# Attention's steps in another sequence on three engines

**Trace summary.** The page is one execution under the profiler, slowest core; times in us unless marked ns, Lnnn a source line. Parts: engine busy times, 40 slices in busy tenths (PEclk is TensorE's granted clock), DMA queues, the critical chain, the costliest instruction groups (busy, mean ns, idle before and its releaser), DMA issues.

```text
span 788.7 us, 13924 instructions
## 1 busy us (share of the span) xinstructions
PE 768.4 (97%) x5590; PEld 601.8 (76%) x5590; DVE 403.1 (51%) x752; ACT 310.1 (39%) x676; POOL 211.8 (27%) x126
## 2 busy tenths in 40 slices
PE   7999999999998999999999999999999999999998
PEld 3566666666665678888888888888888888889997
DVE  4778778778778553543633034713035622039206
ACT  2677777777776543224201112112122112132213
POOL 4699988888950000000001000001000010000000
PEclk9899999999999999999999999999999999999999
DMA  6778686776671653255002340011530020400630
GB/s 184 139 188 212 166 209 169 167 210 167 178 181 46 179 199 106 83 212 134 0 1 107 108 136 24 0 40 81 178 76 1 1 107 27 160 1 1 251 123 28
DMA packets 70736, 90.35 MB, mean 115 GB/s; under 512 B 24080, under 2 KB 52624, under 8 KB 67856
## 3 DMA queue, kind: packets, MB, share of 16 engines
q1 hardware_dynamic: 70240, 88.86, 39.6%
q10 hardware_dynamic: 432, 0.59, 0.2%
HBM read 62.53 MB, written 13.63 MB: 97 GB/s over the span
## 4 chain that ended last, share of the span: by engine, by line
PE 86%; DMA 4%; DVE 4%; issue 2%; POOL 2%; ACT 2%; SPq 1%; ACTq 0%; DVEq 0%; POOLq 0%
PE ps_out L794 9%; PE ps_y L868 8%; PE ps_y L869 8%; PE ps_y L870 8%; PE ps_h L869 8%; PE ps_h L868 8%; PE ps_h L870 8%; PE ps_scores L736 6%; PE ps_ring L868 4%; PE ps_ring L869 4%; PE ps_ring L870 4%; PE ps_turn L763 3%; PE ps_scores L738 2%; DMA moved<-parts 2%; DVE neg_max L1149 1%
## 5 line engine op out<-in xcount | busy, mean ns | idle before, releaser
L1232 DVE SCALAR_TENSOR_TENSOR h_lo<-ps_h,h_hi 128x512 fp32r<-128x512 f32 (+1 forms) x80 | 51.0, 638 | 287.7 <-ACT h_hi L1056 287.7
L1056 ACT ACTIVATE h_hi<-ps_h 128x512 fp32r<-128x512 f32 (+1 forms) x80 | 44.5, 556 | 299.0 <-PE ps_h L870 298.9
L1149 DVE TENSOR_REDUCE neg_max<-ps_scores 128x1 f32<-128x576 f32 (+1 forms) x160 | 119.8, 751 | 46.1 <-PE ps_scores L738 38.8
L989 ACT ACTIVATE probs<-ps_scores,neg_max 128x576 f32<-128x576 f32 (+1 forms) x160 | 118.6, 741 | 60.3 <-DVE neg_max L1149 59.0
L868 PE MATMUL ps_y<-h_hi,w_hi 128*128 128x512 f32 (+1 forms) x320 | 119.0, 372 | 1.3 <-DVE h_lo L1232 1.3
L868 PE MATMUL ps_h<-normed_hi,w_hi 128*128 128x512 f32 (+1 forms) x320 | 119.8, 374 | 0.0
L869 PE MATMUL ps_h<-normed_lo,w_hi 128*128 128x512 f32 (+1 forms) x320 | 119.2, 373 | 0.0
L870 PE MATMUL ps_h<-normed_hi,w_lo 128*128 128x512 f32 (+1 forms) x320 | 119.2, 373 | 0.0
L870 PE MATMUL ps_y<-h_hi,w_lo 128*128 128x512 f32 (+1 forms) x320 | 118.3, 370 | 0.0
L869 PE MATMUL ps_y<-h_lo,w_hi 128*128 128x512 f32 (+1 forms) x320 | 118.3, 370 | 0.0
L671 POOL TENSOR_TENSOR rstd<-moments,eps 128x1 f32<-128x1 f32 x18 | 4.3, 239 | 404.7 <-DVE moments L1184 403.5
(11 more groups left out here) (145 smaller groups left out, 1344.2 us busy)
## 6 DMA issues: line engine op xcount, KB each, us to landing
moved<-parts SPq DMA_DIRECT2D x28, 432.0 KB, 5.7
raw<-in_qk SPq DMA_DIRECT2D x15, 576.0 KB, 6.8
swapped<-in_qk SPq DMA_DIRECT2D x60, 144.0 KB, 5.3
spare<-in_w_ch SPq DMA_DIRECT2D x16, 512.0 KB, 4.4
v_main<-in_v SPq DMA_DIRECT2D x32, 128.0 KB, 2.5
x_scratch<-tokens SPq DMA_DIRECT2D x16, 256.0 KB, 2.3
wx_hi<-wo_hi_scratch SPq DMA_DIRECT2D x4, 1024.0 KB, 4.7
wx_lo<-wo_lo_scratch SPq DMA_DIRECT2D x4, 1024.0 KB, 6.8
```

The lines of the kernel that those rows point to most:

```text
L989: act.activation(p[0:rows, h, :].rearrange("p (c n) -> p c n", c=2), ps_scores[h][0:rows, :, 0:NC], ACT.Exp, bias=neg_max[0:rows, par, t, ...
L1056: act.activation(h_hi[:, f % 2, 0:CHS[c]], ps_h[f % 2][:, 0:CHS[c]], ACT.Relu).then_inc(h_hi_ready, 1)
L1149: dve.tensor_reduce(neg_max[0:rows, pair % 2, t, h:h + 1], ps_scores[h][0:rows, :, 0:NC], AX.XY, ALU.max, negate=True).then_inc(max_ready, 1)
L1232: dve.scalar_tensor_tensor(out=h_lo[:, f % 2, 0:CHS[c]], in0=ps_h[f % 2][:, 0:CHS[c]], scalar=0.0, in1=h_hi[:, f % 2, 0:CHS[c]].bitcast(F3 ...
```

**Starting point.**

| | before |
|---|---|
| median of three runs | 787.07 us |
| the profiled execution, its own time | 790.48 us |
| span of its trace | 788.7 us |
| TensorE busy | 768.4 us (97%) |
| VectorE busy | 403.1 us (51%) |
| ScalarE busy | 310.1 us (39%) |
| GpSimd busy | 211.8 us (27%) |
| maxima (L1149), 160 | 119.8 us, 751 ns each |
| exponentials (L989), 160 | 118.6 us, 741 ns each |

**Computes.**

```python
q_rot, k_rot = rotate(q), rotate(k)
scores = scale * np.matmul(q_rot, k_rot.transpose(0, 1, 3, 2))
scores = scores - np.max(scores, axis=-1, keepdims=True)
attn = np.exp(scores)
attn = attn / (np.sum(attn, axis=-1, keepdims=True) + 1e-09)
attn_out = np.matmul(attn, v)                       # 4 x 8 x 576 x 64
...
ch = np.maximum(xn @ w_ch1, 0.0) @ w_ch2            # layer norm gives xn
x = x + ch
return gate * (x @ w_val) @ w_out                   # gate: sigmoid of a causal convolution of x
```

**Change tried.** The three lists are replaced; nothing else is. On TensorE, of a pair's first value steps one instead of two stands behind its last scores, and two others stand ahead of the next pair's first scores; the turning of tile 3 moves from ahead of the next pair's scores to between the first scores of head 0 and head 1; value steps 3 and 4 are parted. On ScalarE the copies of tiles 4 and 1 change places with an exponential, and the last exponential is listed in its own pair. On VectorE the copies behind tiles 3, 4 and 1 move, and the second token step goes behind the last maximum.

```diff
 PE_ORDER = [
-    ("last turn", ALL, 3), ("scores", 0, 0), ("last values", 0, 2), ("scores", 1, 0), ("last turn", ALL, 4),
-    ("scores", 0, 1), ("last values", 0, 3), ("last values", 0, 4), ("scores", 1, 1), ("turn", ALL, 0),
-    ("scores", 0, 2), ("last values", 1, 0), ("last values", 1, 1), ("last values", 1, 2), ("scores", 1, 2),
-    ("turn", ALL, 1), ("scores", 0, 3), ("last values", 1, 3), ("last values", 1, 4), ("scores", 1, 3),
-    ("turn", ALL, 2), ("scores", 0, 4), ("last tokens", ALL, 0), ("scores", 1, 4),
-    ("values", 0, 0), ("values", 0, 1),
+    ("last values", 0, 1), ("last values", 0, 2), ("scores", 0, 0), ("last turn", ALL, 3), ("scores", 1, 0),
+    ("last values", 0, 3), ("last turn", ALL, 4), ("scores", 0, 1), ("last values", 0, 4), ("scores", 1, 1),
+    ("turn", ALL, 0), ("scores", 0, 2), ("last values", 1, 0), ("last values", 1, 1), ("last values", 1, 2),
+    ("scores", 1, 2), ("turn", ALL, 1), ("scores", 0, 3), ("last values", 1, 3), ("last values", 1, 4),
+    ("scores", 1, 3), ("turn", ALL, 2), ("scores", 0, 4), ("last tokens", 0, 0), ("scores", 1, 4), ("values", 0, 0),
 ]
 ACT_ORDER = [
-    ("last exps", 1, 4), ("last turn", LOW, 3), ("exps", 0, 0), ("last turn", LOW, 4), ("exps", 1, 0), ("exps", 0, 1),
-    ("last out", 0, 0), ("turn", LOW, 0), ("exps", 1, 1), ("exps", 0, 2), ("last sums", 0, 0), ("exps", 1, 2),
-    ("turn", LOW, 1), ("last out", 1, 0), ("exps", 0, 3), ("exps", 1, 3), ("turn", LOW, 2), ("exps", 0, 4),
+    ("last turn", LOW, 3), ("exps", 0, 0), ("exps", 1, 0), ("last turn", LOW, 4), ("exps", 0, 1), ("last out", 0, 0),
+    ("turn", LOW, 0), ("exps", 1, 1), ("exps", 0, 2), ("last sums", 0, 0), ("turn", LOW, 1), ("exps", 1, 2),
+    ("last out", 1, 0), ("exps", 0, 3), ("exps", 1, 3), ("turn", LOW, 2), ("exps", 0, 4), ("exps", 1, 4),
 ]
 DVE_ORDER = [
-    ("scores", 0, 0), ("last turn", HIGH, 3), ("scores", 1, 0), ("last turn", TAILS, 4), ("scores", 0, 1),
-    ("scores", 1, 1), ("turn", HIGH, 0), ("scores", 0, 2), ("turn", TAILS, 0), ("scores", 1, 2), ("turn", HIGH, 1),
-    ("turn", TAILS, 1), ("scores", 0, 3), ("scores", 1, 3), ("turn", TAILS, 2), ("turn", HIGH, 2),
-    ("last tokens", 0, 0), ("scores", 0, 4), ("last tokens", 1, 0), ("scores", 1, 4), ("turn", TAILS, 3),
+    ("scores", 0, 0), ("last turn", TAILS, 3), ("scores", 1, 0), ("last turn", HIGH, 3), ("scores", 0, 1),
+    ("last turn", TAILS, 4), ("scores", 1, 1), ("turn", HIGH, 0), ("scores", 0, 2), ("turn", TAILS, 0),
+    ("scores", 1, 2), ("scores", 0, 3), ("turn", TAILS, 1), ("turn", HIGH, 1), ("scores", 1, 3), ("turn", TAILS, 2),
+    ("turn", HIGH, 2), ("last tokens", 0, 0), ("scores", 0, 4), ("scores", 1, 4), ("last tokens", 1, 0),
 ]
```

**Outcome.** About level: a run takes 0.45% more time than it did.

The kernel with the change takes 790.44 us, the median of 14 runs (788.43 to 791.97); the kernel before, in 14 runs beside it, took 786.33 us. The ratio is 1.0045 with a 95% interval of 1.0032 to 1.0059: a small slowdown, where a small gain was forecast.

The account below looks back on a forecast made before the run. TensorE was taken to bound the attention, with about 3.5 us of visible idle time to win. Saving 0.1 us in each of sixteen pairs gave 787.07 - 1.6 = 785.5 us, range 780.5 to 791 us.

Parts of the forecast that it names:

- TensorE sets the pace, and little can be won: Attention: TensorE busy 59.12 of 60 us; only part of about 3.5 us idle over sixteen pairs can be won back.
- The sequences of VectorE and ScalarE follow TensorE more closely: In each pair, maxima ahead of evictions save about 0.1 us, 1.6 us over sixteen pairs.
- the loop of scores, maximum and exponential: Attention: the path that can make TensorE wait before next scores into the same bank, at least 1.51 us plus hops.
- the forecast's way to a slower kernel: Head 0's second-to-third scores: 1.7 us gap falls 0.3 us short per pair, 4.8 us, 792 us; slower by over 0.5%: 0.22.
- The last pair gives back 0.5 us at most: End of the last pair: turning starts one value step later, losing about 0.5 us at most.

**Why the prediction was wrong.**

The prediction was 785.5 us, a gain of about 1.6 us against 787.07; measured were 790.44 us against 786.33, a ratio of 1.0045 (1.0032 to 1.0059). It lies inside the range that was given (780.5 to 791 us), but on the other side of the kernel before: a loss in place of a gain.

**The main cause** is one exchange in VectorE's list: the maximum of head 0, tile 3, was put ahead of the two copies of tile 1 out of PSUM, which changed places as well. Made alone in the kernel before, it gave 789.47 us (ratio 1.0031, 1.0013 to 1.0048) and a pair of 14.97 us instead of 14.83. Taken back alone in the change, it gave 788.07 us and a pair of 14.80 us instead of 14.94. The mechanism is in the timeline: the large one of the two copies (HIGH) ends 0.2 us too late for TensorE to turn tile 2 into the same bank, so that turning starts 0.70 us instead of 0.50 us after the start of the scores ahead of it; VectorE's copies of tile 2 and its token step (the scaling of finished tokens) follow, and the next value product, which needs the token step, comes 0.14 us late (3.21 us instead of 3.07). With the large copy alone put ahead of the maximum the pair took 14.81 us, although the small copy (TAILS) stayed behind: the turning needs both, but it is the large copy behind the maximum that comes too late. The median did not fall with the pair there (790.26 us, where about 788 us was expected), so this last step rests on the traces. In eleven pairs between the start and the end of the attention this exchange alone cost 1.55 us in the traces, and the whole change 1.23 us; for all 14 pairs behind the first two, 14 x 0.14 = 2.0 us is an estimate.

Point by point:

- *TensorE sets the pace, and little can be won.* Right. With three spots put back (VectorE's exchange, one of a copy and an exponential on ScalarE, and the place of two late scalings) and the whole new sequence of TensorE kept, the kernel took 786.23 us (ratio 0.9996, 0.9979 to 1.0012), and a pair 14.82 us, for 14.83 before.
- *The sequences of VectorE and ScalarE follow TensorE more closely, maxima ahead of evictions, which saves 0.1 us in a pair.* This step failed, in its sign. ScalarE did wait less for maxima (13.0 us from 60 to 300 us instead of 24.7), but those waits cost nothing: the exponential of head 0, tile 3, stands behind the copy of the value products' result, so head 0's scores of tile 4, which need that exponential, start 1.30 us behind those of head 1, tile 3, before and after. What the earlier maximum pushed back, a copy that frees a bank, was on TensorE's path. The prediction followed the loop of scores, maximum and exponential only; the loop of turning, copy and next turning was left out.
- *TensorE's other work between head 0's second and third scores shrinks to 1.7 us and may fall short of the maximum and exponential between them; this was the forecast's way to a slower kernel.* Nearly right as a size, and not the cause. It became 1.81 us (136.93 to 138.74 us), and the exponential, with the read of its sum, ended 0.08 us ahead of the scores. So it is now just covered, but the boundary as a whole cost nothing: from the pair's first value product to the end of head 0's third scores it took 7.39 us instead of 7.42. The value products in one group of three saved 0.20 us (1.60 us instead of 1.16 + 0.64), and the parted pair of them gave 0.15 us back (0.63 + 0.64 instead of 1.12).
- *The last pair gives back 0.5 us at most, since turning starts one value step later.* Too small, and for another reason. From the guard of the thirteenth pair's sums to the last token turning, the change took 50.16 us against 48.89 and 49.02 in the two traces before. Steps inserted for the next stage hang on named steps of the lists: two scalings of 0.98 us in all came to stand ahead of a token step that TensorE needed, a wait of 1.06 us. From the last pair's first value product to the last token turning the change took 11.56 us, the kernel before 10.82 us, and with these scalings and one exchange on ScalarE put back it took 10.63 us: the later turning by itself cost nothing. Two statistics steps came ahead of a maximum, a wait of 1.24 us in the last pair, but in place of waits of 0.56, 0.55 and 0.36 us; that pair lost 0.15 us (16.58 us for 16.43).

What the two other spots (the copy and exponential on ScalarE, and the two scalings) cost isn't settled one by one: put back together with VectorE's exchange they took the median from 788.07 to 786.23 us, with intervals that overlap, and put back without it they brought nothing (790.79 us). Of them only the scalings have a price in a trace, about 0.9 us at the end of the attention (11.56 to 10.63 us); the exchange on ScalarE was not run alone. In these two traces the scores also waited longer for q and k of late pairs, which a DMA brings (1.81 us in one, 0.57 and 0.93 us in the other, for 0.55 and 0.42 us in the two traces before), so one execution of each doesn't settle it.

The second trace of the kernel before and the trace of the change both start early; their spans are 784.6 and 788.1 us. The change loses 1.48 us until the guard of pair 1's sums, 1.23 us in the next 11 pairs, 1.27 us at the end of the attention, and wins 0.48 us behind it: 3.5 us in all. The first term is one execution against one, with the clock at half for 10 us in the change and not at all in the other; how much of it belongs to the change stays open. With VectorE's exchange alone in the kernel before, these terms were 0.68, 1.55 and 1.64 us, less 0.37, the same 3.5 us. Of its 1.64 us, 1.02 us lie where the clock was at half, with eight value products in 2.03 us instead of 1.19; whether that comes again in other executions is open.

VectorE takes its list in order: the large copy of tile 1 started at 143.53 us, although the last product of the turning that it waits for had started at 141.87 us and ended, by the profile, at 142.09 us. In between VectorE finished one maximum, was idle for 0.25 us until the scores of the next one were there, and took that maximum and the small copy. The Trainium skill, "TensorE: Matmul & The Clock Gate", section "Architectural detail: the array is 16× 32×32, not 1× 128×128", says that ScalarE's and VectorE's queues are strict first-in, first-out; the trace agrees, a ready copy stood for 1.4 us, an idle 0.25 us among them, behind what its list had ahead of it.

The list of waits did not show the cause. From 60 to 215 us it has no wait of TensorE for that copy, neither before nor after: by their modelled ends the scores ahead of the turning last until 144.32 us in the change, and the turning starts at 144.36 us. What showed it were the starts of the same step, measured from the step before it, in both traces.

**What to carry to other kernels.**

When an in-order engine serves two loops of the bottleneck, a step that is moved earlier in one can be paid for in the other, here with 0.14 us in every pair: look at what it pushes back, and whether a buffer's release is among it. An engine's shorter waits are no gain by themselves; the step that closes the period decides, here a copy of 0.68 us and a token step of 0.49 us. And a list that other code inserts into by name carries those insertions along: follow them for the first and the last round as well.

**What the runs showed of the hardware.**

The start. The last rotation add of pair 0 on VectorE took 2.39 us in the first trace of the kernel before, and 0.62 us in the change's; over all eight traces it is 0.62 or 0.63 us in three and 2.39 to 2.85 us in five. The three come to the guard of pair 1's sums at 49.85 to 51.33 us, the five at 52.79 to 53.95 us, so the long add goes with the late starts. The timeline of the kernel before, GpSimd's first product and VectorE's add:

```profile
12.14 2.63 POOL L648 TENSOR_TENSOR raw<-raw,cos 128x1152 f32<-128x1152 f32 x1 [10.29 <-DMA swapped<-in_qk]
...
12.87 2.39 DVE L1143 TENSOR_TENSOR tokens<-raw,swapped 128x448 f32<-128x448 f32 x1
```

GpSimd started 0.73 us ahead of VectorE there and ended at 14.77 us, and VectorE's add ended 0.49 us after that; in the change VectorE's add ran from 11.70 to 12.32 us, ahead of GpSimd's start at 12.43 us, and was not held up. In the second trace of the kernel before VectorE began 0.03 us ahead of GpSimd (12.44 and 12.47 us); its add took 0.62 us, and GpSimd's product 3.06 us instead of 2.63. In all five traces with the long add GpSimd had started first, in the other three VectorE. The Trainium skill, "SBUF — State Buffer", section "SBUF: two separate sides", says that the two engines share a port pair as a lock, which whoever starts first keeps for its whole instruction; for VectorE this holds, among others, for an operation with two SBUF inputs, as this add is. The traces agree with it, with 0.62 or 2.39 us of the add by who began; no run here moved GpSimd's start by itself.

The clock. After a first idle stretch of 1.86 us on TensorE in both, the granted clock stayed at 1.00 (2.4 GHz) in the second trace of the kernel before, and lay at 0.50 (1.2 GHz) from about 16 to 26 us in the change. The rows of 18 to 20 us, first the second trace of the kernel before, then the change (clock third from the end):

```profile
18.00:20.00 2.00, 1.49 (x14) 0.61 (x13) 1.34 (x4) 1.56 (x4) 1.92 (x2) 1.00 1.05 191
```

```profile
18.00:20.00 2.00, 1.97 (x12) 0.88 (x12) 1.16 (x3) 1.14 (x4) 2.00 (x1) 0.50 0.97 167
```

In the other six traces the clock was at half for between 3 and 7 us there, so a single trace of the start says little about an edit. Behind the start, up to the end of the attention, it fell once more in one of the eight traces only, that of the kernel before with VectorE's tile 1 changed: at 0.50 from about 254.1 to 257.5 us, after TensorE had been idle for 1.25 us. In the change a gap of 1.24 us and one of 1.06 us at the same place left it at 1.00.
